# Weight splitting held back in the prologue, and shared between GpSimd and ScalarE in tile 0

## The diff under test

- The loads of k for the first two blocks are issued from ScalarE's queue, those of q stay on SyncE's.
- GpSimd splits weight block 0 and then waits until the fourth softmax block of tile 0 is normalised before it takes block 1.
- Of blocks 10 to 31 ScalarE does the rounding, two per step from step 1 of tile 0 on, after the step's activations; GpSimd does the subtraction.
- In tile 0 the bursts stand at steps 3, 7, 11, 14, the turns by TensorE at 6, 10, 13 (before 5, 9, 13), the copies by ScalarE at 1, 5, 9, 12 (before 1, 4, 8, 12), and VectorE's splits of x at 4, 8, 12, 15 (before 5, 9, 13, 15). A turn also waits for the split of x of the block before.

```diff
--- before.py
+++ after.py
@@ -50,7 +50,10 @@
 
 
     BURST_AT = {2: 0, 6: 1, 10: 2, 14: 3}
-    BURST_AT_0 = {3: 0, 6: 1, 10: 2, 14: 3}
+    BURST_AT_0 = {3: 0, 7: 1, 11: 2, 14: 3}
+    SPLIT_AT_0 = {4: 0, 8: 1, 12: 2, 15: 3}
+    PE_TURN_AT_0 = {6: 1, 10: 2, 13: 3}
+    COPY_TURNED_AT_0 = {1: 0, 5: 1, 9: 2, 12: 3}
     SPLIT_AT = {5: 0, 9: 1, 13: 2, 15: 3}
     TURN_AT = {0: (0, 1), 3: (1, 0), 4: (1, 1), 7: (2, 0), 8: (2, 1), 11: (3, 0), 12: (3, 1)}
     Y_SLOT = [0, 1, 2, 0]
@@ -166,6 +169,7 @@
         v_late = [sem(f"v_late{i}") for i in range(2)]
         raw_loaded = [sem(f"raw_loaded{i}") for i in range(RAW)]
         weight_hi = sem("weight_hi")
+        act_hi = sem("act_hi")
         weight_split = sem("weight_split")
         ident_zeroed = sem("ident_zeroed")
         ident_made = sem("ident_made")
@@ -238,6 +242,7 @@
         in_at = [blocks.index(b) + 1 for b in in_block]
         out_at = [blocks.index(b) + 1 for b in out_block]
         N1 = len(blocks)
+        BY_ACT = range(10, N1)
 
 
         for i in range(MB):
@@ -365,8 +370,8 @@
             def load_late_v(i):
                 sp.dma_start(v_at[2 + i], v[0, 2 + i].rearrange("p (j n) -> p j n", n=P)).then_inc(v_late[i], 16)
 
-            load_qk(0, 0, 0, False)
-            load_qk(1, 0, 1, False)
+            for kt in range(2):
+                sp.dma_start(q_sb[:, kt], q[0, kt]).then_inc(qk_loaded[kt], 16)
             load_weights(0)
             load_late_qk(0)
             load_v(0, 0, 0, False)
@@ -447,11 +452,20 @@
                 .then_inc(ident_made, 1)
 
             for i, (_, hi, lo, freed, count) in enumerate(blocks):
+                if i in BY_ACT:
+
+                    pool.wait_ge(act_hi, i - BY_ACT[0] + 1)
+                    nc.gpsimd.tensor_tensor(lo, raw[:, i % RAW], hi.bitcast(F32), ALU.subtract)\
+                        .then_inc(weight_split, 1)
+                    continue
                 if count:
                     pool.wait_ge(freed, count)
+                if i == 1:
+
+                    pool.wait_ge(probs_ready, KT)
                 pool.wait_ge(raw_loaded[i % RAW], 16 * (i // RAW + 1))
                 nc.gpsimd.tensor_copy(hi, raw[:, i % RAW]).then_inc(weight_hi, 1)
-                pool.wait_ge(weight_hi, i + 1)
+                pool.wait_ge(weight_hi, i + 1 - (len(BY_ACT) if i >= N1 else 0))
                 nc.gpsimd.tensor_tensor(lo, raw[:, i % RAW], hi.bitcast(F32), ALU.subtract)\
                     .then_inc(weight_split, 1)
 
@@ -484,6 +498,8 @@
             def turn(n, ps, probs_n):
 
                 pe.wait_ge(probs_ready, n + 1)
+                if n > KT:
+                    pe.wait_ge(x_split, n)
                 for j in range(CH // 2):
                     b = slice(P * j, P * j + P)
                     to = ps[:, 0, b] if n < KT else ps[:, j // 2, P * (j % 2):P * (j % 2) + P]
@@ -575,8 +591,8 @@
             def tile(t, first, last, ahead):
                 for f in range(FB):
                     bursts = BURST_AT_0 if first else BURST_AT
-                    if first and f in (5, 9, 13):
-                        turn(KT + f // 4, att_ps, probs[:])
+                    if first and f in PE_TURN_AT_0:
+                        turn(KT + PE_TURN_AT_0[f], att_ps, probs[:])
                     if not last and f in bursts:
                         kt = bursts[f]
                         attend(t + 1, kt, att_ps, probs_t, False)
@@ -696,6 +712,8 @@
 
         @block.scalar
         def _(act):
+            for kt in range(2):
+                act.dma_start(k_sb[:, kt], k[0, kt]).then_inc(qk_loaded[kt], 16)
             act.preload_act_table_set("natural_log_exp_and_others")
 
             def exp_probs(t, kt, probs_n):
@@ -717,6 +735,10 @@
                         to = probs_t[D * c:D * c + D, a].rearrange("p (b j) q -> p b j q", b=2)
                         step = nc.scalar.copy(to, part[:, :, :, c])
                     step.then_inc(turned_copied[a], 1)
+
+            def round_weight(i):
+                act.wait_ge(raw_loaded[i % RAW], 16 * (i // RAW + 1))
+                nc.scalar.copy(blocks[i][1], raw[:, i % RAW]).then_inc(act_hi, 1)
 
             def round_x(t, kt, slot, ahead):
                 if kt < KT - 1 or ahead:
@@ -798,8 +820,11 @@
                         round_combo(combo_at(t, f))
                     if last and f in (12, 13, 14):
                         round_t(0, f - 12)
-                    if first and f in (1, 4, 8, 12):
-                        copy_turned_beside(KT + f // 4)
+                    if first and f >= 1:
+                        for i in range(8 + 2 * f, min(10 + 2 * f, N1)):
+                            round_weight(i)
+                    if first and f in COPY_TURNED_AT_0:
+                        copy_turned_beside(KT + COPY_TURNED_AT_0[f])
                 if not first:
                     act.wait_ge(y_stored[0], 32 * t)
                     act.wait_ge(y_stored[2], 16 * t)
@@ -1060,8 +1085,8 @@
                         turn(t + 1, *TURN_AT[f])
                     if f == FB - 1 and ahead:
                         turn(t + 2, 0, 0)
-                    if first and f in SPLIT_AT:
-                        split_x(t + 1, SPLIT_AT[f], 1 - slot, att_ps)
+                    if first and f in SPLIT_AT_0:
+                        split_x(t + 1, SPLIT_AT_0[f], 1 - slot, att_ps)
                     if scored_next:
                         shift(*scored_next, att_ps, probs[:], True, True)
                     k = combo_at(t, f)
```

## The program it belongs to

```python
scores = scale * np.matmul(q_c, k_c.transpose(0, 1, 2, 4, 3))   # chunks of 64 tokens, 64 wide heads
attn = np.exp(scores - np.max(scores, axis=-1, keepdims=True))
attn = attn / (np.sum(attn, axis=-1, keepdims=True) + 1e-09)
x = np.matmul(attn, v_c)                                         # to 4608 tokens x 512
...
h = x @ w_in                                                     # 512 x 2048
g = np.maximum(h, 0.0) + np.log1p(np.exp(-np.abs(h)))
y = g @ w_out                                                    # 2048 x 512
...
h = np.maximum(np.maximum(y @ w1, y @ w2), y @ w3)               # each 512 x 768
return h @ w_out2                                                # 768 x 512
```

## Where the time went without the edit

| what | value |
|---|---|
| time, median of 3 (lowest, highest) | 1399.61 us (1399.4, 1401.59) |
| profiled execution, its span | 1399.92 us, 1398.1 us |
| TensorE matmul busy | 1380.3 us (99%) |
| VectorE, ScalarE, GpSimd busy | 962.6, 736.5, 85.2 us |
| TensorE's waits at L480 for k and late k loads (0 to 190 us) | 4.9 and 2.5 us, 2 times each |
| TensorE's waits at L490 for probabilities in the prologue | 3.8 us (2 times) and 0.7 us |
| TensorE's waits after the prologue (0 to 190 us) | L490 for probabilities 2.4 us, once; L462 for g 0.6 us, once |

### Its profile

The page is one execution under the profiler, slowest core; times in us unless marked ns, Lnnn a source line. Parts: engine busy times, 40 slices in busy tenths (PEclk is TensorE's granted clock), DMA queues, the critical chain, the costliest instruction groups (busy, mean ns, idle before and its releaser), DMA issues.

```text
span 1398.1 us, 25626 instructions
## 1 busy us (share of the span) xinstructions
PE 1380.3 (99%) x9860; PEld 1203.0 (86%) x9860; DVE 962.6 (69%) x1727; ACT 736.5 (53%) x1411; POOL 85.2 (6%) x82
## 2 busy tenths in 40 slices
PE   6999999999999999999999999999999999999999
PEld 4788888888888888888888888999999999999998
DVE  6877888888878888888887666745445464554633
ACT  4656665656565656565655665433433443344432
POOL 5860000000000000000000000300000000000000
PEclk9999999999999999999999999999999999999999
DMA  7422122112131221121211438744536354454532
GB/s 247 138 75 83 55 75 76 61 53 99 45 107 60 69 83 54 61 91 51 102 46 38 143 121 291 259 139 148 186 132 201 125 174 156 161 174 143 167 129 91
DMA packets 89834, 164.74 MB, mean 118 GB/s; under 512 B 9968, under 2 KB 10224, under 8 KB 89712
## 3 DMA queue, kind: packets, MB, share of 16 engines
q1 hardware_dynamic: 89712, 163.09, 35.1%
HBM read 127.66 MB, written 35.39 MB: 117 GB/s over the span
## 4 chain that ended last, share of the span: by engine, by line
PE 96%; DVE 2%; DMA 1%; ACT 0%; SPq 0%; issue 0%
PE pair L462 22%; PE pair L463 22%; PE pair L464 22%; PE pair L568 9%; PE pair L571 9%; PE pair L570 9%; PE pair L513 2%; PE pair L480 1%; DMA res_win<-w_scratch 0%; DVE gsum L1076 0%; DVE expo L1071 0%; DMA k_sb<-k_dram 0%; DVE row_sum L940 0%; DMA y_scratch<-stage 0%; DVE expo L948 0%; PE pair L490 0%
## 5 line engine op out<-in xcount | busy, mean ns | idle before, releaser
L568 PE MATMUL pair<-t_hi,res_win 128*128 128x256 f32 x882 | 243.7, 276 | 0.2 <-DMA res_win<-w_scratch 0.2
L571 PE MATMUL pair<-t_lo,res_win 128*128 128x256 f32 x882 | 243.6, 276 | 0.0
L570 PE MATMUL pair<-t_hi,res_win 128*128 128x256 f32 x882 | 243.6, 276 | 0.0
L462 PE MATMUL pair<-x_hi,win_hi 128*128 128x512 f32 x576 | 229.5, 398 | 0.6 <-DVE gsum L1079 0.6
L463 PE MATMUL pair<-x_hi,win_lo 128*128 128x512 f32 x576 | 225.2, 391 | 0.0
L464 PE MATMUL pair<-x_lo,win_hi 128*128 128x512 f32 x576 | 225.1, 391 | 0.0
L462 PE MATMUL pair<-g_hi,wout_hi 128*128 128x512 f32 x576 | 224.2, 389 | 0.1
L463 PE MATMUL pair<-g_hi,wout_lo 128*128 128x512 f32 x576 | 224.1, 389 | 0.0
L464 PE MATMUL pair<-g_lo,wout_hi 128*128 128x512 f32 x576 | 224.0, 389 | 0.0
L733 ACT CAST g_hi<-gsum 128x512 fp32r<-128x512 f32 x144 | 89.5, 621 | 229.9 <-DVE gsum L1079 229.6
L568 PEld LDWEIGHTS pair<-t_hi,res_win 128*128 128x128 f32 x882 | 165.6, 188 | 0.8 <-issue 0.4
(11 more groups left out here) (114 smaller groups left out, 2306.7 us busy)
## 6 DMA issues: line engine op xcount, KB each, us to landing
res_win<-w_scratch SPq DMA_DIRECT2D x273, 256.0 KB, 3.5
w_scratch<-combo SPq DMA_DIRECT2D x63, 256.0 KB, 2.0
y_scratch<-stage SPq DMA_DIRECT2D x36, 256.0 KB, 2.3
y_raw<-y_scratch SPq DMA_DIRECT2D x36, 256.0 KB, 4.0
out_dram<-stage SPq DMA_DIRECT2D x35, 256.0 KB, 2.0
q_sb<-q_dram SPq DMA_DIRECT2D x34, 256.0 KB, 2.9
k_sb<-k_dram SPq DMA_DIRECT2D x34, 256.0 KB, 3.1
v_sb<-v_dram SPq DMA_DIRECT2D x34, 256.0 KB, 3.5
```

What stands on the lines that cost most here:

```text
L462: pe.matmul(ps, w_hi, x_hi_, start=start, stop=False)
L568: pe.matmul(ps, hi, t_hi[:, i, kt], start=opens and kt == 0, stop=False, skip_group_check=True)
L570: pe.matmul(ps, lo, t_hi[:, i, kt], start=False, stop=False, skip_group_check=True)
L571: mm = pe.matmul(ps, hi, t_lo[:, i, kt], start=False, stop=kt == 1, skip_group_check=True)
```

## Measured

New time over old: 1.0045, so close to no change.

The changed kernel takes 1406.15 us, the median of five runs (1404.35 to 1408.18), against 1399.61 us before: a ratio of 1.0045, 95% interval 1.0034 to 1.0055. It is slower by 6.5 us. The profiled execution is the fastest of the five, 1404.35 us, with a span of 1402.6 us; before it was 1399.92 and 1398.1 us. So the two traces hold 4.5 of the 6.5 us.

The account below looks back on a forecast made before the run. TensorE was taken to bound nearly all of the kernel, except the prologue and one stand in tile 0. Prologue -4.0, stand -3.6, new waits +3.6 gave -4.0 us: 1395.6 us, range 1391.5 to 1399.0.

Parts of the forecast that it names:

- The two gains: Prologue and tile 0: 4.0 us less before the first weight product, 3.6 us less at TensorE's one stand in tile 0.
- the prologue: Before the first weight product: keeping GpSimd's splitting back and loading k from a second queue should save 4.0 us.
- the stand at the old turn of step 5: Tile 0: TensorE idle 2.44 us, 3.6 us with the lowered clock; turning at step 6 should remove it.
- VectorE's stretched rows: Prologue softmax blocks: without GpSimd beside them, two multiplies should save 0.90 + 0.91 us and a tiny add about 1.0.
- the new waits: Tile 0, steps 1 and 10: ScalarE, rounding blocks in program order, waits for their loads; 3.6 us lost for both.
- ScalarE's for blocks 10 and 11 in step 1: Tile 0: ScalarE needs both blocks before copying turned probabilities; the burst of step 3 may stand about 2 us.
- for block 28 in step 10: Tile 0: its load waits for the scores of step 11's burst; the last turn may stand 2 to 3 us.
- GpSimd's delay: Tile 0: GpSimd, kept back from blocks 1 and on, was taken to start some 5 us later.
- The only price of a load: Kernel before: a load issued at 30.71 us was used at 33.98, 3.3 us later.
- The old stand of 2.44 us: Tile 0, kernel before: TensorE idle for probabilities turned two steps after their burst; 3.6 us with granted clock 0.83.
- The way to no gain: Tile 0: both waits in full, each dropping the clock, about 4 us each, 1400 us; chance of within 0.2%: 0.30.

## Review

### Why the prediction was wrong

**Main cause.** ScalarE was given weight block 28 to round in step 10, but that block's load waits until the burst of step 11 has freed q's and k's buffers, and it lands 6.0 us after that burst. ScalarE stood 4.24 us, and everything behind it in its order was late; the turn of step 13 stood 4.62 us, and TensorE then ran nine matmuls at half clock. With the loads of blocks 28 and 29 alone moved ahead of that wait the kernel took 1399.59 us in place of 1406.15, and the stand fell to 0.4 us.

**The two gains were sized right.** The prediction gave 4.0 us for the prologue; 3.56 us were measured at the first weight product, 4.16 us at the product of step 1. It gave 3.6 us for the stand at the old turn of step 5; 3.74 us came back between steps 4 and 8. How much of the prologue's gain comes from holding GpSimd back is less sure than it looked. With everything else of the change in place, it brought 1.64 us at the product of step 1 (25.57 against 27.21 us; 1.6 to 2.3 us over the three kernels with it and the two without), not the 2.8 us that VectorE's stretched rows had added up to. Two reasons are in the traces: once VectorE was quick, ScalarE's copies of turned probabilities set the pace between the third and fourth block; and a prologue with GpSimd beside it isn't the same in every execution (29.73, 29.92 and 27.89 us with the same instructions), so one trace of it is a poor measure. Issuing k from a second queue brought about 0.5 us against the kernel before. That the parts came to 4 us is in part luck.

**The step that failed is the price of the new waits.** The prediction named both of them, ScalarE's for blocks 10 and 11 in step 1 and for block 28 in step 10, and counted 3.6 us back for the two. Measured were 3.30 us between steps 2 and 3 and 7.76 us between steps 12 and 14, 11.1 us together. Another 1.07 us were lost at step 2, where the prediction had put nothing. These things were left out or sized too small:

- GpSimd's delay. It was taken as some 5 us; GpSimd began block 1 6.2 us later than before (18.29 against 12.11 us) and was done with block 9 7.4 us later (37.99 against 30.58 us). About 2 us were priced for the burst of step 3, which stood 2.85 us.
- VectorE's step 0. Coming earlier, it met GpSimd still splitting, where before GpSimd had just then waited 3.40 us for a load; two of its rows took 1.47 and 0.98 us in place of 0.68 and 0.69, and TensorE stood 1.72 us at step 2 in place of 0.65. With GpSimd not held back the loss there was 1.17 us, so it comes from tile 0 starting earlier.
- The load of block 28. The only price of a load in the prediction was 3.3 us from issue to use, read from one load of the kernel before. Here the issue of the q load ahead of it took 1.49 us and that of k 0.43 us, and the load itself 4.00 us: 6.0 us from the burst's end to the block.
- What follows in order. ScalarE's step 11, VectorE's step 11 with a multiply that took 1.47 us beside GpSimd, and VectorE's split of x of step 12, for which the turn now waits as well, all lie between the block and the turn, and the turn stands only two steps behind its burst.
- The clock. Behind the stand of 4.62 us nine matmuls followed each other every 0.43 us, and the later ones every 0.23 us again; with the turn (1.09 us against 0.60 before) that is about 2.3 us. The old stand of 2.44 us, in a window with a granted clock of 0.83, had shown this effect, and the count of 3.6 us for both waits left no room for it.

**The way to no gain was the right one, and too cheap.** Both waits in full, each with a fall of the clock, was priced at 4 us each and 1400 us. The stand of step 13 alone cost 7.76 us.

**Was it the schedule rather than the load?** Both have a part. With only the new places of bursts and turns in the old kernel, and all weights on GpSimd, the turn of step 13 still stood 3.25 us in the profiled execution: there GpSimd got block 28 late and split it beside VectorE's work for that turn. With the loads earlier that stand was 0.6 us. So in both kernels the late load is what fills the short distance. Another limit shows when TensorE comes early: with the rounding one step later, or with GpSimd not held back and blocks 28 and 29 loaded earlier, TensorE came to step 12 nearly 6 us ahead, and 2.0 and 1.9 us of the stand stayed with no load being waited for. There ScalarE and VectorE by turns set the pace from 60 us to the turn, with VectorE's rows in part stretched beside GpSimd (a tiny add took 1.17 us, alone 0.18). How much of these 2 us is the short distance and how much GpSimd was not tried.

**Holding GpSimd back didn't pay in this schedule.** Without the wait the changed kernel took 1402.20 us in place of 1406.15; with blocks 28 and 29 loaded earlier it took 1397.62 us without the wait and 1399.59 with it. GpSimd starts late, so blocks 10 and 11 come late to ScalarE, which waited 2.25 and 1.51 us for them before it copied the probabilities for the burst of step 3; TensorE stood there 2.85 us, and the 1.64 us won in the prologue were more than gone: at step 3 it was 1.87 us behind the kernel without the wait. With the rounding begun one step later, the hold kept, neither wait was there and the kernel took 1397.24 us, 0.21% less than before (ratio 0.9979, 0.9970 to 0.9989). Whether the hold gains anything there was not tried.

**What stays open.** The trace of the changed kernel holds 4.5 of the 6.5 us, and of the 4 us between it and the kernel without the hold the traces hold 1.70 us at step 14. Behind a stand of 3.16 us at step 3 the clock fell in the trace of the changed kernel with blocks 28 and 29 loaded earlier; behind one of 2.85 us in the changed kernel's it didn't. That other executions of the changed kernel lost the clock at step 3 too, and so the rest, is likely but no trace shows it. Nor was the turn's added wait for the split of x tried by itself; in the chain the split ends 1.2 us after the probabilities are ready.

### What to carry to other kernels

When work is handed to an engine that takes its list in order, check for every piece where its input's load stands in the loading engine's list and what that list waits for there; a piece asked for one step before its load may start holds back all that follows it. Price such a wait to the consumer at its end, through each engine between and with the clock that a long stand of TensorE costs, and not by the load alone. A delay put in to relieve one stage should be followed to the first step that needs what was delayed.

### What was not expected of the hardware

Stands of TensorE of nearly the same length did different things to its clock. At step 2 it fell behind a stand of 1.77 us (granted clock 0.55 just after, with blocks 28 and 29 loaded earlier) and stayed up behind one of 1.80 us (1.00, with GpSimd not held back); behind 2.44 us in the kernel before (0.83 in that window) and 3.16 us it fell, behind 2.85 us it stayed up.

Contention between VectorE and GpSimd came out differently from execution to execution. From VectorE's first row sum to the first weight product of tile 0 it took 15.41, 14.94 and 13.24 us in three kernels with the same prologue beside GpSimd, 13.79 and 14.54 us in the two that load k from the second queue but don't hold GpSimd back, and 12.36, 12.10 and 12.29 us in the three that do both.
